# Second layer of a two-layer network: the first product as seven block products on 512-token tiles, with the second weights streamed

### What does this kernel compute?

```python
def _moe_ref(x, w_in, w_out):                 # first layer: 512 -> 2048 -> 512
    h = x @ w_in
    g = np.maximum(0.01 * h, h)
    return (g @ w_out).astype(np.float32)

def _moe2_ref(x, w_in, w_out, a, b):          # second layer: 512 -> 2048 -> 512
    h = x @ w_in
    h2 = h * h
    h3 = h2 * h
    P = a[0] + a[1] * h + a[2] * h2 + a[3] * h3
    Q = 1.0 + np.abs(b[0]) * np.abs(h) + np.abs(b[1]) * h2
    g = P / (Q + 1e-06)
    return (g @ w_out).astype(np.float32)
```

### What does the change do?

The second layer takes its tokens in 6 tiles of 512 (two halves of 256). Its first product handles two slices of hidden units at a time as a 2 by 2 block product (the model dimension in two halves, the tokens in two halves, two slices) made of seven block products instead of eight. Each is 6 matmuls of 256 columns into a half bank of PSUM. The sums of weight blocks are made by GpSimd while the first layer runs and stored in device memory; so are the seven sums of blocks of the first layer's output. The products are added up partly in PSUM by TensorE itself and partly by ScalarE copies (u2 seeded from P1, u2 and u3 kept in SBUF) and two VectorE additions (c22, c12), for which TensorE waits in the middle of a step. A step of the second layer is one pair of slices on 512 tokens: 42 matmuls of 256 columns and, for two earlier slices, 24 of 512; there are 48 steps. The activation has the same seven VectorE and six ScalarE operations for each slice, on 512 columns, in a new order and with a lag of five slices. The block weights of the first product (7 instead of 4 blocks) stay in SBUF; the second product's weights are streamed through four slots, 512 KB for each slice of each tile.

```diff
...
 KT = D_MODEL // P
 NF = D_FF // P
 LAG = 3
+PIECES = 6
 G_RING = 4
 RAW = 4
...
+HALF = TILE // 2
+PAIRS = NF // 2
+COMBOS = PRODUCTS = 7
+TILE_B = 512
+HALF_B = TILE_B // 2
+TILES_B = BATCH * SEQ // TILE_B
+OUT_BLOCKS = TILE_B // P
+STEPS_B = TILES_B * PAIRS
+UNITS_B = 2 * STEPS_B
+IN_W = COMBOS * 2 * P
+X_SLOTS = 8
+W_SLOTS = 4
+G_SLOTS = 3
+LAG_B = 5
+A11, A12, A22, S1, S2, S3, S4 = range(COMBOS)
+P1, P6, P2, P7, P5, P4, P3 = range(PRODUCTS)
+WEIGHTS_OF = {P1: A11, P6: S2, P2: A12, P7: S3, P5: S1, P4: A22, P3: S4}
 NEG = -3.0e38
...
+    def hidden_of(k):
+        return (k // 2) % PAIRS + (PAIRS if k % 2 == 0 else 0)
+    def bank_of(k):
+        return (LOWER if k % 2 == 0 else UPPER)[(k // 2) % 2]
...
+                for slot in range(2):
+                    sp.wait_ge(y_stored[slot], y_stores(slot, COMBOS * (t + 1)))
+            def load_x2(m, i):
+                j = (PRODUCTS * m + i) % X_SLOTS
+                sp.dma_start(x2[:, j, :, :, :].rearrange("p l k n -> p (l k n)").bitcast(F32),
+                             x2_in[m, i, :, :, :].rearrange("p q n -> p (q n)")).then_inc(x2_loaded[j], 16)
+            def load_pair(b):
+                sp.wait_ge(g_used, STEPS_A - NF + 2 * b + 2)
+                sp.dma_start(w_pairs[b][:, 0:2 * IN_W].bitcast(F32), w2_in[b, :, :]).then_inc(w2_in_loaded[b], 16)
+            def load_out(k):
+                q, f = k % W_SLOTS, hidden_of(k)
+                for low in (0, 1):
+                    sp.dma_start(w_pairs[2 * q + low][:, 2 * IN_W:].bitcast(F32), w2_out[f, :, low, :]
+                                 ).then_inc(w2_out_loaded[q], 16)
+            def next_out(k):
+                if W_SLOTS <= k < UNITS_B:
+                    sp.wait_ge(g_used, STEPS_A + k - W_SLOTS + 1)
+                    load_out(k)
...
+            def part_y(t, i, what):
+                n = COMBOS * t + i
+                if n >= 2:
+                    pool.wait_ge(y_stored[n % 2], y_stores(n % 2, n))
+                high, low = (y_parts[:, n % 2, l, :, :] for l in (0, 1))
+                nc.gpsimd.tensor_scalar(high, what, 1.0, 0.0, ALU.mult, ALU.add).then_inc(y_high_ready, 1)
+                pool.wait_ge(y_high_ready, n + 1)
+                nc.gpsimd.tensor_tensor(low, what, high.bitcast(F32), ALU.subtract).then_inc(y_split, 1)
+            def parts_y(t):
+                b11, b12, b21, b22 = (y[:, 2 * k:2 * k + 2, HALF * n:HALF * (n + 1)] for k in (0, 1) for n in (0, 1))
+                pool.wait_ge(y_saved, KT * t + 2 * KT)
+                part_y(t, 0, b11)
+                part_y(t, 1, b21)
+                part_y(t, 2, b22)
+                nc.gpsimd.tensor_tensor(y_sum[:, :, :], b12, b11, ALU.subtract).then_inc(y_summed, 1)
+                pool.wait_ge(y_summed, 4 * t + 1)
+                part_y(t, 3, y_sum[:, :, :])
+                nc.gpsimd.tensor_tensor(b12, b22, b12, ALU.subtract).then_inc(y_summed, 1)
...
+            def gemm2_b_block(k, j):
+                q, unit = k % W_SLOTS, k % NF
+                if j == 0:
+                    pe.wait_ge(w2_out_loaded[q], 32 * (k // W_SLOTS + 1))
+                    pe.wait_ge(g_lo_ready, STEPS_A + k + 1)
+                if unit == 0:
+                    if k == 0:
+                        pe.wait_ge(y_saved, KT * TILES + j + 1)
+                    else:
+                        pe.wait_ge(o_saved, OUT_BLOCKS * (k // NF - 1) + j + 1)
+                bank = psum[:, ACC_B[j], :]
+                hi, lo = (g[:, k % G_SLOTS, P * j:P * (j + 1)] for g in (g2_hi, g2_lo))
+                w_hi, w_lo = (w_pairs[2 * q + low][:, 2 * IN_W:] for low in (0, 1))
+                nc.tensor.matmul(bank, hi, w_hi, start=(unit == 0), stop=False)
+                nc.tensor.matmul(bank, hi, w_lo, start=False, stop=False)
+                last = nc.tensor.matmul(bank, lo, w_hi, start=False, stop=(unit == NF - 1))
+                if unit == NF - 1 and j < OUT_BLOCKS - 1:
+                    last.then_inc(o_ready, 1)
+                if j == OUT_BLOCKS - 1:
+                    last.then_inc(g_used, 1)
...
+            def mark_written(bank):
+                nc.tensor.matmul(psum[:, bank, 0:HALF_B], w_pairs[0][:, 0:P], x2[:, 0, 0, 0, :], start=True, stop=True,
+                                 skip_group_check=True)
+            def product(n, i):
+                b, load = n % PAIRS, PRODUCTS * (n // PAIRS) + i
+                if n < PAIRS and i == 0:
+                    pe.wait_ge(w2_in_loaded[b], 16)
+                if b == 0:
+                    pe.wait_ge(x2_loaded[load % X_SLOTS], 16 * (load // X_SLOTS + 1))
+                upper, lower = psum[:, UPPER[n % 2], :], psum[:, LOWER[n % 2], :]
+                to = {P1: upper[:, 0:HALF_B], P2: upper[:, 0:HALF_B], P5: upper[:, HALF_B:], P3: upper[:, HALF_B:],
+                      P6: lower[:, 0:HALF_B], P7: lower[:, 0:HALF_B], P4: lower[:, 0:HALF_B]}[i]
+                for k in range(2):
+                    at_w = 2 * P * WEIGHTS_OF[i] + P * k
+                    hi, lo = (w_pairs[b][:, low + at_w:low + at_w + P] for low in (0, IN_W))
+                    high, low = (x2[:, load % X_SLOTS, l, k, :] for l in (0, 1))
+                    nc.tensor.matmul(to, hi, high, start=(i == P1 and k == 0), stop=False, skip_group_check=True)
+                    nc.tensor.matmul(to, hi, low, start=False, stop=False, skip_group_check=True)
+                    last = nc.tensor.matmul(to, lo, high, start=False, stop=(k == 1), skip_group_check=True)
+                last.then_inc(product_ready[i], 1)
+            def step_b(n):
+                if n < 2:
+                    if n == 0:
+                        pe.wait_ge(w2_in_loaded[0], 16)
+                        pe.wait_ge(x2_loaded[0], 16)
+                    else:
+                        pe.wait_ge(h_free, STEPS_A)
+                    mark_written(LOWER[n])
+                else:
+                    pe.wait_ge(h_free, STEPS_A + 2 * n - 2)
+                product(n, P1)
+                gemm2_block(2 * n, 0)
+                gemm2_block(2 * n, 1)
+                pe.wait_ge(u2_seeded, n + 1)
+                product(n, P6)
+                product(n, P2)
+                gemm2_block(2 * n, 2)
+                pe.wait_ge(u2_ready, n + 1)
+                product(n, P7)
+                product(n, P5)
+                gemm2_block(2 * n, 3)
+                gemm2_block(2 * n + 1, 0)
+                gemm2_block(2 * n + 1, 1)
+                pe.wait_ge(c22_ready, n + 1)
+                product(n, P4)
+                product(n, P3)
+                gemm2_block(2 * n + 1, 2)
+                gemm2_block(2 * n + 1, 3)
...
-            def tile_b(i, tp, last_tile, first_tile=False):
-                t = 2 * i + tp
-                n0 = STEPS_A + 2 * NF * i + NF * tp
-                for f in range(LAG, NF + LAG):
-                    if f < NF - len(SOONER) or not last_tile:
-                        if f == NF:
-                            pe.wait_ge(x2_loaded[1 - tp], 32 * i + 32 * (tp + 1))
-                        gemm1(n0 + f, f % NF, (tp + f // NF) % 2, True)
-                    if f == LAG and isinstance(t, int) and t == 1:
...
+            for n in range(STEPS_B):
+                step_b(n)
+            for h in range(2 * STEPS_B, UNITS_B + LAG_B):
+                for j in range(OUT_BLOCKS):
+                    gemm2_block(h, j)
...
+            def seed_u2(n):
+                act.wait_ge(product_ready[P1], n + 1)
+                if n >= 2:
+                    act.wait_ge(h_free, STEPS_A + 2 * n - 3)
+                nc.scalar.copy(psum[:, LOWER[n % 2], 0:HALF_B], psum[:, UPPER[n % 2], 0:HALF_B]).then_inc(u2_seeded, 1)
+            def keep_u2(n):
+                act.wait_ge(product_ready[P6], n + 1)
+                act.wait_ge(c12_ready, n)
+                nc.scalar.copy(u2_kept, psum[:, LOWER[n % 2], 0:HALF_B]).then_inc(u2_ready, 1)
+            def keep_u3(n):
+                act.wait_ge(product_ready[P7], n + 1)
+                act.wait_ge(c22_ready, n)
+                nc.scalar.copy(u3_kept, psum[:, LOWER[n % 2], 0:HALF_B]).then_inc(u3_ready, 1)
+            def save_y(t):
+                act.wait_ge(y_split, COMBOS * t)
                 for d in range(KT):
                     if d < KT - 1:
                         act.wait_ge(y_ready, (KT - 1) * t + d + 1)
                     else:
                         act.wait_ge(g_used, NF * t + NF)
-                    nc.scalar.copy(x_hi[:, b, d, :], psum[:, ACC_A[d], 0:TILE]).then_inc(yh_saved, 1)
...
+            def step_b(n):
+                k = 2 * n - 2
+                ends = n > PAIRS and n % PAIRS == 2
+                m = n // PAIRS - 1
+                if 0 <= k < UNITS_B:
+                    magnitude(k)
+                    linear(k)
+                if n < STEPS_B:
+                    seed_u2(n)
+                if 0 <= k < UNITS_B:
+                    cubic(k)
+                if 2 <= k < UNITS_B + 2:
+                    round_g(k - 2)
```

(249 more changed lines are left out.)

555 lines of the change are left out of this document (230 added, 325 removed).

### Where does the old version spend its time?

One profiled execution on the slowest core, in us unless ns is written; L12 is line 12 of the kernel. 1 busy time (PEld: TensorE's weight loads), 2 busy tenths in 40 slices (PEclk: granted clock), 3 DMA queues, 4 the chain that ended last, 5 costly groups with the idle time before them and its releaser, 6 DMA issues.

```text
span 1138.8 us, 23082 instructions
## 1 busy us (share of the span) xinstructions
PE 1127.4 (99%) x8881; PEld 1057.3 (93%) x8881; DVE 787.5 (69%) x1514; ACT 588.8 (52%) x1424; POOL 128.9 (11%) x130
## 2 busy tenths in 40 slices
PE   7999999999999999999999999999999999999998
PEld 6999999999999999999999999999999999999997
DVE  5665555655556655554228888888888888888887
ACT  4323333333343333333227677676777667776766
POOL 3991221111211111000000000000000000000000
PEclk9999999999999999999999999999999999999999
DMA  7662525335352254300975020020202002020000
GB/s 267 194 210 82 208 92 185 103 108 190 139 186 103 78 188 171 140 2 1 346 257 209 1 84 1 1 84 1 84 1 81 3 1 84 1 84 1 28 1 28
DMA packets 43017, 114.78 MB, mean 101 GB/s; under 512 B 4896, under 2 KB 5024, under 8 KB 42912
## 3 DMA queue, kind: packets, MB, share of 16 engines
q1 hardware_dynamic: 42912, 113.33, 28.5%
HBM read 77.66 MB, written 35.65 MB: 100 GB/s over the span
## 4 chain that ended last, share of the span: by engine, by line
PE 96%; DVE 2%; DMA 1%; ACT 1%; issue 1%; SPq 0%
PE psum L588 15%; PE psum L586 15%; PE psum L587 15%; PE psum L603 8%; PE psum L627 8%; PE psum L628 8%; PE psum L626 8%; PE psum L604 8%; PE psum L605 8%; PE psum L545 1%; PE psum L509 1%; DMA spare<-groups_in 1%; DVE g_lo L1053 0%; DVE scratch L1050 0%; ACT g_hi L805 0%
## 5 line engine op out<-in xcount | busy, mean ns | idle before, releaser
L586 PE MATMUL psum<-x_hi,w_hi 128*128 128x384 f32 x1016 | 340.8, 335 | 0.5 <-DVE scratch L1050 0.3
L588 PE MATMUL psum<-x_hi,w_lo 128*128 128x384 f32 x1016 | 341.2, 336 | 0.0
L587 PE MATMUL psum<-x_lo,w_hi 128*128 128x384 f32 x1016 | 340.3, 335 | 0.0
L586 PEld LDWEIGHTS psum<-x_hi,w_hi 128*128 128x128 f32 x1016 | 190.8, 188 | 6.7 <-issue 1.1
L587 PEld LDWEIGHTS psum<-x_lo,w_hi 128*128 128x128 f32 x1016 | 190.7, 188 | 5.4
L1050 DVE TENSOR_TENSOR scratch<-psum,scratch 128x384 f32<-128x384 f32 x128 | 71.3, 557 | 176.3 <-ACT scratch L799 174.8
L588 PEld LDWEIGHTS psum<-x_hi,w_lo 128*128 128x128 f32 x1016 | 190.6, 188 | 0.0
L603 PE MATMUL psum<-g_hi,w_hi 128*128 128x384 f32 x512 | 176.1, 344 | 0.0
L604 PE MATMUL psum<-g_lo,w_hi 128*128 128x384 f32 x512 | 171.2, 334 | 0.0
L605 PE MATMUL psum<-g_hi,w_lo 128*128 128x384 f32 x512 | 171.1, 334 | 0.0
L799 ACT ACTIVATE scratch<-psum 128x384 f32<-128x384 f32 x128 | 63.8, 498 | 180.2 <-PE psum L588 174.5
(11 more groups left out here) (95 smaller groups left out, 1488.2 us busy)
## 6 DMA issues: line engine op xcount, KB each, us to landing
scratch<-groups_in SPq DMA_DIRECT2D x23, 768.0 KB, 6.6
raw<-weights_in SPq DMA_DIRECT2D x64, 256.0 KB, 4.3
scratch<-groups_in SPq DMA_DIRECT2D x23, 512.0 KB, 5.1
w_hi_scratch<-w_high SPq DMA_DIRECT2D x32, 256.0 KB, 4.5
w_lo_scratch<-raw SPq DMA_DIRECT2D x32, 256.0 KB, 5.2
w_hi<-w_hi_scratch SPq DMA_DIRECT2D x32, 256.0 KB, 3.7
w_lo<-w_lo_scratch SPq DMA_DIRECT2D x32, 256.0 KB, 4.3
x_hi_scratch<-x_hi SPq DMA_DIRECT2D x8, 768.0 KB, 3.3
```

Of the source, the lines that this page charges most:

```text
L586: nc.tensor.matmul(bank, hi, x_hi[:, b, k, :], start=(k == 0), stop=False)
L587: nc.tensor.matmul(bank, hi, x_lo[:, b, k, :], start=False, stop=False)
L588: last = nc.tensor.matmul(bank, lo, x_hi[:, b, k, :], start=False, stop=(k == KT - 1))
```

### How long did it take before?

| | before |
|---|---|
| time, median of 3 runs | 1140.75 us (1138.88 to 1142.56) |
| span of the profiled execution | 1138.8 us |
| TensorE busy (matmul) | 1127.4 us, 99% |
| TensorE weight loads busy | 1057.3 us, 93% |
| VectorE busy | 787.5 us, 69% |
| ScalarE busy | 588.8 us, 52% |
| GpSimd busy | 128.9 us, 11% |
| share of TensorE in the chain that ended last | 96% |

### What was predicted before the run?

The prediction took TensorE, never pausing in the second layer, as the bound, with c22 slightly late after the change. It summed 1140.75 - 16 (steps) + 8 (filling and draining) to about 1133 us, between 1112 and 1168.

### What happened to the run time?

The kernel now needs 1.6% more time.

| | before | after |
|---|---|---|
| time, median | 1139.82 us (1138.86 to 1142.56) | 1157.73 us (1155.97 to 1159.54) |
| span of the profiled execution (its time) | 1138.8 us (1138.88 us) | 1155.6 us (1157.41 us) |
| TensorE busy | 1127.4 us | 1118.9 us |
| VectorE busy | 787.5 us | 791.6 us |
| ScalarE busy | 588.8 us | 623.1 us |

The kernel became slower: ratio 1.0155, 95% interval 1.0134 to 1.0176.

The account below looks back on a forecast made before the run.

Parts of the forecast that it names:

- the rival that was named: Second layer: the in-order exchange between TensorE, ScalarE and VectorE takes 11.4 us a step, about 1166 us; slower had chance 0.31.
- the steady step: Second layer: 10.35 us of matmuls and c22 some 0.3 us late, so 10.7 us a step, 514 us, 16 us saved.
- matmuls of the second layer: Second layer on TensorE: from 530 us for 128 slices to 497 us for 48 steps, 33 us less.
- TensorE's wait for c22 in a steady step: Second layer, each step: c22 comes some 0.3 us late, making 10.35 us of matmuls a 10.7 us step.
- filling the pipeline: Start of the second layer: last tile's copies precede the second step's activation; with draining it gives back about 8 us.
- draining: End of the second layer: five slices drain behind one activation chain; with filling, about 8 us given back.
- The first layer stays bound by TensorE: First layer: TensorE still sets its time; no loss or gain was entered in the sum.
- The reason given (seed, rounding, low part, c22 in program order): Second layer, each step: following seed, rounding, remainder and c22 in program order puts c22 some 0.3 us late.
- The fear that a weight load of 188 ns would set the distance of 256-column matmuls: Second layer on TensorE: the saving of 33 us holds only if the load hides under a 0.115 us matmul; mostly expected.

### Why was the prediction wrong?

The forecast was 1133 us, 7 us faster; measured were 1157.73 us, 1.55% slower. Main cause: the change gives GpSimd 182 us more work (311.4 instead of 128.9 us busy), and while GpSimd works on SBUF, many VectorE operations on SBUF take longer (one with two SBUF inputs 1.34 instead of 0.69 us), and TensorE then waits for them. With most of GpSimd's new work on the first layer's output left out, the changed kernel took 1145.38 us (ratio 1.0055 instead of 1.0155), and VectorE was busy 20 us less with the same operations (771.2 instead of 791.6 us); with 143 us of useless GpSimd subtractions added to the old kernel and nothing else changed, that one took 1152.12 us (ratio 1.0108), and VectorE was busy 22 us more (809.2 instead of 787.5 us). In the traces 12 of the 17 us went with that GpSimd work: 6.7 us in the first layer and 5.4 us in the first four steps of the second. What was left came back through the order of work on ScalarE: with its rounding and its copies of the last first-layer tile moved as well, the time fell by another 8.4 us, to 1137.02 us.

The measured time lies inside the stated range and near the 1166 us of the rival that was named, a step of 11.4 us by the exchange between the engines, but not for that rival's reason: the steady step took 10.84 us, near the forecast. The loss arose in the first layer (8 us), in the first four steps of the second (15 us, with 8 forecast for these and the end) and in five steps with output copies (7 us).

The sum as forecast and as the two traces have it, in us:

| term | forecast | traces |
|---|---|---|
| matmuls of the second layer | -33 | -29 (128 slices of 4.185 to 48 steps of 10.55) |
| TensorE's wait for c22 in a steady step | +17 | +13 (44 steps of 0.29) |
| five steps in which ScalarE copies outputs | 0 | +7 (12.17 instead of 10.84) |
| filling the pipeline (first four steps) | +8, with draining | +15 (49.85 with 34.7 of matmuls) |
| draining, last copy and store | in the line above | +3 |
| first layer | 0 | +8 (601.7 instead of 593.3) |
| sum | -8 | +17 |

- "The first layer stays bound by TensorE" is the step that failed. The forecast looked at the second layer's engines alone and gave the new GpSimd work no price and no reason for that; GpSimd had been busy for 11% of the span before. But VectorE's operations grew where GpSimd ran: 8 columns from 0.16 to 0.97 us, 512 columns from 0.69 to 1.34 us. TensorE, which waited 0.2 us for VectorE from 60 to 600 us before, waited 6.4 us there after the change. Leaving out GpSimd's sums and splits of the first layer's output brought back 6.7 of the 8.4 us in one trace, and 5.0 us in the trace with ScalarE's two moves added. The trace before held the sign: a VectorE subtraction of 384 columns took 1.65 us beside a GpSimd one and 0.56 us without.
- The filling was named (the last tile's copies in front of the activation) and priced at about 8 us together with the draining; the filling alone took 15 us. Without GpSimd's sums and splits these steps took 5.4 us less. Moving ScalarE's four copies to the end of the step cut the wait there from 4.2 to 1.5 us, but as long as GpSimd ran, the next step waited longer instead. After these waits TensorE's granted clock was 0.57 from 636 to 641 us, mostly at the lower of its two levels, 1.2 GHz: 512-column matmuls started every 0.43 us instead of 0.23 us.
- The steady step was forecast well: 10.7 us, measured 10.84, with c22 late by 0.3 us. The reason given (seed, rounding, low part, c22 in program order) is shown for a third of it: moving the rounding ahead of the seed took 0.1 us off each step, and VectorE then waited for another link of the same exchange. That the saving of this part came out at 16 us as forecast owes something to luck: the matmuls of both kernels were put too low, a slice at 4.14 us (4.185) and a step at 10.35 us (10.55), and the wait a little too high (0.35 for 0.29 us). The fear that a weight load of 188 ns would set the distance of 256-column matmuls did not come true: they start every 0.12 us.
- The output copies were not priced: the five steps in which ScalarE also makes four copies of 512 columns took 12.17 instead of 10.84 us. TensorE's longer wait there is for c22 again, so ScalarE's place in the same chain is the likely reason; no run left these copies out.
- The streamed second weights cost nothing that the traces show: 512-column matmuls start every 0.23 us as before, and no wait on these loads is among the listed ones.

With ScalarE's rounding moved, its copies moved and most of GpSimd's new work left out, the kernel took 1137.02 us, ratio 0.9976 (0.9962 to 0.9990). So with that work left out the seven products are worth about 3 us. But the second layer needs that work; that a complete kernel with seven products is faster than the one before is not shown.

### What carries over to other kernels?

Work given to an idle GpSimd isn't free: price it by the VectorE operations on SBUF that it will meet, from the places in the trace before where the two already meet, and look whether TensorE waits for one of those, also in a stage that the change doesn't seem to touch. When products are saved by extra sums, list who makes the sums and where they stand in each engine's order: 29 us less of matmuls became 17 us more in all. And when one wait of an in-order exchange is moved, look which wait ends last then: here it was the next link after a third of the gain, or the next step.

### What did the runs show of the hardware?

A GpSimd operation of about 1 us stretched VectorE operations even of 8 columns (0.16 to 0.97 us), and one of 512 columns with two SBUF inputs (0.69 to 1.34 us), while VectorE's maximum with one input in PSUM kept its mean of 557 ns and a reciprocal of 8 columns in SBUF its 0.20 us. Weight loads of 128 columns are recorded at 190 ns each and still follow one another at 0.12 us, so their records overlap, and the recorded length is no floor for the distance of matmuls. Waits of about 4 us were followed by stretches at a lower granted clock (0.57 from 636 to 641 us); with GpSimd's work left out and both moves made, the longest wait was 1.5 us and the clock 1.00 from 605 to 640 us.
